# Last stage: h stays in its PSUM bank until it has been multiplied by its cosine

## What was changed

ScalarE's pass over the bank no longer copies: it writes `h * 1/(2 pi) + ROUND` to `h_ang`, the first of the four passes of the angle. VectorE makes the other three, reads h from the bank in the second of them and in the gate, and gives the bank back after the gate, which now stands at the end of the same tile's turn. `h_raw` is gone; the addresses behind it stay as they were.

```diff
-        h_raw = [sb(f"h_raw{i}", [128, TB]) for i in range(HB)]
         h_ang = [sb(f"h_ang{i}", [128, TB]) for i in range(HB)]
         ang_tmp = sb("ang_tmp", [128, TB])
+        at[0] = angles + (HB * 2 + 1) * TB * 4
         half_pi = sb("half_pi", [128, 1])
+        round_sb = sb("round_sb", [128, 1])
...
                     act.wait_ge(gated_lo, TILES * UNITS1 + t + 1 - HB)
-                    nc.scalar.activation(h_raw[k % HB][:, :], ps[:, k % 2, :], ACT.Copy).then_inc(bank_free, 1)
+                    nc.scalar.activation(h_ang[k % HB][:, :], ps[:, k % 2, :], ACT.Identity, scale=INV_2PI,
+                                         bias=round_sb[:, 0:1]).then_inc(turns, 1)
                     if not (first and k < 2):
                         gated_high(t - 2, k - 2)
...
             def angle(t, k):
-                h, a = h_raw[k % HB][:, :], h_ang[k % HB][:, :]
-                dve.wait_ge(bank_free, 2 + TILES * UNITS1 + t + 1)
-
-                dve.wait_ge(gated_lo, TILES * UNITS1 + t + 1 - HB)
-                nc.vector.tensor_scalar(a, h, INV_2PI, ROUND, ALU.mult, ALU.add).then_inc(turns, 1)
-                dve.wait_ge(turns, 4 * t + 1)
-                nc.vector.tensor_scalar(a, a, -ROUND, None, ALU.add).then_inc(turns, 1)
-                dve.wait_ge(turns, 4 * t + 2)
-                r = ang_tmp[:, :]
-                nc.vector.scalar_tensor_tensor(r, a, -TWO_PI_A, h, ALU.mult, ALU.add).then_inc(turns, 1)
-                dve.wait_ge(turns, 4 * t + 3)
+                a, r = h_ang[k % HB][:, :], ang_tmp[:, :]
+                dve.wait_ge(turns, t + 1)
+                nc.vector.tensor_scalar(a, a, -ROUND, None, ALU.add).then_inc(whole, 1)
+                dve.wait_ge(whole, t + 1)
+                nc.vector.scalar_tensor_tensor(r, a, -TWO_PI_A, ps[:, k % 2, :], ALU.mult,
+                                               ALU.add).then_inc(reduced, 1)
+                dve.wait_ge(reduced, t + 1)
                 nc.vector.scalar_tensor_tensor(a, a, -TWO_PI_B, r, ALU.mult, ALU.add).then_inc(angle_done, 1)
-                dve.sem_inc(turns, 1)
 
             def gate(t, k):
                 dve.wait_ge(cos_done, t + 1)
-                nc.vector.tensor_tensor(h_ang[k % HB][:, :], h_ang[k % HB][:, :], h_raw[k % HB][:, :],
+                nc.vector.tensor_tensor(h_ang[k % HB][:, :], h_ang[k % HB][:, :], ps[:, k % 2, :],
                                         ALU.mult).then_inc(gated, 1)
+                dve.wait_ge(gated, t + 1)
+                dve.sem_inc(bank_free, 1)
...
                     angle(t, k)
-                    if not (first and k == 0):
-                        gate(t - 1, k - 1)
...
                     if k >= 7 and k % FT == 3:
                         add_sums(u, k // FT - 1, first)
+                    gate(t, k)
```

More of the change, by code:

```diff
@@ L234, in build @@
         acc_again = sem("acc_again")
-        h_copied = sem("h_copied")
+        reduced = sem("reduced")
         turns = sem("turns")
+        whole = sem("whole")
         angle_done = sem("angle_done")
@@ L663, in _ @@
             step(nc.vector.memset(half_pi[:, :], HALF_PI))
+            step(nc.vector.memset(round_sb[:, :], ROUND))
             for s, n in ((merged_dve, RING), (av_done, 1), (state_new, 2 * Q), (y_added, 2), (x_ready, KT),
@@ L916, in _ @@
                 cos_unit(u, False)
-            gate(TILES * UNITS2 - 1, TILES - 1)
             for m in range(KT):
```

## The computation

```python
def _moe2_ref(x, w_in, w_out):        # x 3072 x 384, w_in 384 x 2048, w_out 2048 x 384
    h = x @ w_in
    g = h * np.cos(h)
    return (g @ w_out).astype(np.float32)
```

## Baseline

| | before |
|---|---|
| time, median of 3 runs (lowest to highest) | 1502.77 us (1502.01 to 1505.24) |
| span of the profiled execution | 1498.8 us |
| TensorE matmul busy | 1421.2 us (95%) |
| VectorE busy | 959.9 us (64%) |
| ScalarE busy | 638.9 us (43%) |
| GpSimd busy | 477.2 us (32%) |

### Profiler output for the unedited kernel

How to read it: one execution, slowest core, us unless ns; L and a number is a source line. 1 busy time by engine, 2 the same in 40 slices (tenths; PEclk the granted TensorE clock), 3 DMA queues, 4 the chain that set the end, 5 groups by cost and what they waited for, 6 DMA issues and landing times.

```text
span 1498.8 us, 25029 instructions
## 1 busy us (share of the span) xinstructions
PE 1421.2 (95%) x8646; PEld 1129.3 (75%) x8646; DVE 959.9 (64%) x1230; ACT 638.9 (43%) x1280; POOL 477.2 (32%) x424
## 2 busy tenths in 40 slices
PE   7788787999999999999999999999989999999998
PEld 4565655788888888888888888888767777877886
DVE  7989998443333334333433343335699999999998
ACT  7889998311111111111111112122455555555654
POOL 8989998310110110101101101011244344344322
PEclk9989998999999999999999999999999999999999
DMA  4444443211011110110111101001000000000011
GB/s 144 144 139 138 142 151 125 73 38 40 14 35 41 37 35 14 42 35 14 35 42 35 35 14 42 35 14 35 28 0 21 21 20 22 0 21 0 1 63 64
DMA packets 24264, 73.13 MB, mean 49 GB/s; under 512 B 4128, under 2 KB 4256, under 8 KB 24224
## 3 DMA queue, kind: packets, MB, share of 16 engines
q1 hardware_dynamic: 24080, 72.64, 14.8%
q10 hardware_dynamic: 144, 0.00, 0.0%
HBM read 63.15 MB, written 4.77 MB: 45 GB/s over the span
## 4 chain that ended last, share of the span: by engine, by line
PE 59%; issue 16%; DVE 13%; ACT 7%; POOL 4%; DVEq 0%; POOLq 0%; ACTq 0%
PE ps L1040 28%; PE ps L1050 27%; DVE ang_tmp L871 4%; POOL h_lo L456 3%; ACT r_late L501 3%; ACT a_half L525 2%; DVE h_ang L878 2%; DVE h_ang L868 1%; POOL w_split L420 1%; DVE a_half L752 1%; DVE h_ang L866 1%; DVE k_sc L705 1%; PE ps L985 1%; PE ps L1013 1%; PE ps L932 1%
## 5 line engine op out<-in xcount | busy, mean ns | idle before, releaser
L1050 PE MATMUL ps<-h_hi,w_split 128*128 128x512 f32 x1728 | 584.1, 392 | 19.9 <-POOL h_lo L456 19.9
L1040 PE MATMUL ps<-x_hi,w_split 128*128 (+1 forms) x1728 | 590.1, 396 | 0.0
L791 DVE SCALAR_TENSOR_TENSOR h_lo<-ps,h_hi 128x512 fp32r<-128x512 f32 x192 | 132.7, 691 | 488.5 <-ACT h_hi L600 488.5
L1050 PEld LDWEIGHTS ps<-h_hi,w_split 128*128 128x128 f32 x1728 | 324.4, 188 | 103.7 <-POOL h_lo L456 32.1
L600 ACT ACTIVATE h_hi<-ps 128x512 fp32r<-128x512 f32 x192 | 114.7, 597 | 641.1 <-PE ps L1040 641.1
L1040 PEld LDWEIGHTS ps<-x_hi,w_split 128*128 128x128 f32 x1728 | 324.5, 188 | 77.3 <-issue 0.2
L1040 PE MATMUL ps<-x_lo,w_split 128*128 (+1 forms) x864 | 342.1, 396 | 0.0
L1050 PE MATMUL ps<-h_lo,w_split 128*128 128x512 f32 x864 | 336.6, 390 | 0.0
L420 POOL TENSOR_TENSOR w_split<-w_raw,w_split 128x512 f32 (+1 forms) x72 | 102.1, 1420 | 698.5 <-ACT w_split L552 698.5
L456 POOL TENSOR_TENSOR h_lo<-h_ang,h_hi 128x512 fp32r<-128x512 f32 x96 | 124.4, 1295 | 287.8 <-ACT h_hi L622 287.8
L394 POOL TENSOR_TENSOR r_sc<-rk,pw_up 48x256 f32<-48x256 f32 x192 | 190.6, 1007 | 16.9 <-DVE dp_sum L681 3.8
(11 more groups left out here) (82 smaller groups left out, 1169.4 us busy)
## 6 DMA issues: line engine op xcount, KB each, us to landing
rk<-rk_groups SPq DMA_DIRECT2D x24, 768.0 KB, 4.3
vv<-v_groups SPq DMA_DIRECT2D x24, 512.0 KB, 3.4
p_bc<-p_rows SPq DMA_DIRECT2D x48, 256.0 KB, 3.1
w_raw<-w_up SPq DMA_DIRECT2D x12, 768.0 KB, 4.8
w_raw<-w_dn SPq DMA_DIRECT2D x12, 768.0 KB, 5.4
out<-acc SPq DMA_DIRECT2D x5, 768.0 KB, 3.7
x_raw<-y_sb SPq DMA_DIRECT2D x36, 96.0 KB, 2.4
x_raw<-y_sb SPq DMA_DIRECT2D x12, 64.0 KB, 2.0
```

Of the source, the lines that this page charges most:

```text
L791: nc.vector.scalar_tensor_tensor(h_lo[k % HB][:, :], ps[:, k % 2, :], 0.0, h_hi[k % HB][:, :].bitcast(F32), ALU.max, ALU.subtract).then_in ...
L1040: last = nc.tensor.matmul(ps[:, k % 2, :], up(parity, w, i, k % FT), x[:, i, ds(col, TB)], start=i == 0 and n == 0, stop=i == KT - 1 and n ...
L1050: last = nc.tensor.matmul(ps_acc[half][:, m, :], down(parity, w, ft, m), h[k % HB][:, :], start=ft == 0 and n == 0, stop=ft == FT - 1 and ...
```

## Measured

Run time went up by 8.8%.

The changed kernel takes 1637.82 us (median of 4 runs, 1634.54 to 1641.48) against 1504.01 us for the kernel before in the same set of runs: a ratio of 1.088, 95% interval 1.0858 to 1.0903, or 134 us more.

A forecast was written before the change was run, and what follows sets the result against it. The prediction took a serial ring through three engines, from up product to gate, as the bound: 5.51 us plus 0.25 handovers, 5.76 a tile against 4.40, over 96 tiles 131 us more, 1634 us; it predicted 1636 us, range 1605 to 1675.

The forecast's parts named there:

- VectorE set the pace before: Last stage of the kernel before: VectorE busy 97.66 of 100 us, 4.40 us a tile; TensorE alone would need 4.23.
- the sum: Last stage, per tile: durations of 5.51 us plus an estimated 0.25 for handovers and refilling TensorE, 5.76 us against 4.40.
- the ring: Last stage, one turn per tile, nothing overlapped: up product, bank read, high part, absolute value, sine, gate; 5.51 us before handovers.
- VectorE's passes fit beside the ring: Last stage: VectorE's three remaining passes and the POOL subtraction fit beside the 5.76 us a tile.
- The clock: Last stage: an idle third of TensorE could lower its clock and lengthen the turn, so the range reaches to 1675 us.
- The other side: Last stage: ScalarE's and VectorE's passes overlap up products, TensorE limits, 16 us less, 1486 us; faster by over 0.2%: 0.03.

## Looking back

### Why the prediction was right

The forecast was 1636 us, slower by 131 us from a sum of 5.76 us a tile; the kernel took 1637.82 us against 1504.01 us.

**The main cause.** The bank is now given back after the gate, and ScalarE's order makes the gate of a tile wait for the read of the next tile's bank. With two banks this puts one up product, one read, the high part, the absolute value, the sine and the gate in series, 5.72 us a tile in the chain of waits, where the kernel before took 4.41 us on average. Over 95 turns this is 129 of the 135 us between the two profiled spans. It takes both halves, and each was taken out alone: with the bank given back early, after a copy, the kernel took 1557.65 us; with the bank held until the same gate, but the absolute value and the sine moved into the tile's own turn on ScalarE, 1542.43 us.

**That VectorE set the pace before.** Held in part only, and the forecast did not hang on it. The prediction read this from VectorE's 97.66 busy us in 100. But 71 of the 95 turns before took 4.3 us or less, most of them 4.15, and there TensorE was full as well: from 1420 to 1480 us it started 262 products without a gap, 18 of them in 4.12 us. The 24 longer turns (4.7 to 5.8 us, one of 7.4), most of them where GpSimd also prepares weights, make the mean 4.41. So there were about 24 us in all to be won above 4.15 us a turn, and the sum needed only the mean.

**That the ring passes through ScalarE.** The prediction put ScalarE's high part, absolute value and sine in the ring because of ScalarE's order. Held. Swapping two calls on ScalarE, so that the high part comes behind the sine, changes the work of no engine. It shortened the turn from 5.72 to 5.20 us and the kernel to 1588.69 us, 49 us less, where the 0.52 us from the start of the high part to that of the absolute value gave 50.

**That VectorE's passes fit beside the ring, so that the removed one is worth nothing.** Held. One pass of the removed form put back in, 0.49 us a tile, left the time at 1637.37 us. VectorE's gain of 117 us of busy time is off the path: the gate waits 2.5 us a turn for the sine. The removed pass is only 47.5 us of that gain. The larger part is the second of the three remaining angle passes, which went from 1.465 to 0.688 us (140.6 to 66.0 us in all): before, in 70 of 95 turns it ran beside GpSimd's low part and took 1.67 to 1.83 us, in the other 25 it took 0.69; after, it reads h from the bank and hardly ever runs beside GpSimd.

**The place of the gate as such.** The change also moved the gate into the same tile's turn. That is not the cause, with the bank held: putting the gate back behind the next tile's angle passes made the kernel slower still, 1736.28 us, since the angle passes and the up product then stand in one ring. But it is not free either. With the bank given back early, after a second ScalarE pass that copies it, the kernel stayed 54 us above the kernel before, because the angle passes, absolute value, sine and gate of a tile now follow one another, 4.98 us a turn. How much of that is the gate's place, how much the second ScalarE pass, and how much GpSimd's low part, which runs beside the last angle pass there (1.66 us instead of 0.70), was not taken apart.

**The sum.** Durations of 5.51 us from the kernel before and an estimated 0.25 for handovers made 5.76 us a tile; 5.72 us is an ordinary turn, and 5.76 us the mean over the stage. Its terms were off and made up for each other: the up product takes 2.38 us in the chain, not 2.25, of which 0.11 is its first matmul after the idle time (0.34 us to the start of the next, not 0.23); the read takes 0.687 us, not 0.60; but ScalarE's passes overlap at their ends, so the read and the high part cost 0.59 and 0.62 of the turn and the absolute value 0.55, and a hop between engines only 0.02 to 0.10 us. The mean, too, holds two turns of 8.02 and 7.79 us at the stage's start that the sum did not have. So the path was right, but that the forecast came within 2 us of the median is luck.

**The clock.** The range reached up to 1675 us for a lower TensorE clock, with a third of TensorE idle. The clock was lower at the start of the stage (0.91 from 1066 to 1085 us, where one up product came after 2.05 us of idle time) and a little at its end (0.95 from 1600 to 1633 us); from 1200 to 1300 us it was 1.00, with TensorE busy for 76.69 of 100 us. It was a real danger, though: with the bank held and the gate put back into the next tile's turn, the idle time ahead of an up product grew from 1.3 to 1.8 us, the clock over the stage fell to 0.91, and 36 of 95 turns took 7.5 to 7.9 us instead of 6.24, 54 us in all.

**The other side**, a ring that does not bind and TensorE as the limit at 1486 us, did not occur in any of these runs; the nearest was the one with ScalarE's order changed, at 1542.43 us.

### What to carry to other kernels

Before a buffer is held longer, write down the chain from its release to its next release through every engine's program order, waits of other tiles included, and add up the durations; with two buffers that ring is the turn as soon as it is longer than the work of the busiest engine. Then look at what stands in the ring only because of the order on an engine: moving such an instruction behind the one that closes the ring was worth the time from its start to that of the next instruction (0.52 us a turn here, for an instruction of 0.62), and work on an engine outside the ring changed nothing (0.49 us a turn added, 1637.37 us).

### What the runs showed of the hardware

- A read of the bank with a bias taken from memory costs more than a copy: 0.687 us in the changed kernel against 0.598 us in the kernel before for 128x512, 0.09 us more. The two also differ in function and scale, which no run takes apart. The Trainium skill, "ScalarE: Activation LUTs", section "What ACT_TABLE_LOAD costs", says that each bias given as a pointer adds about 93 ns to such an instruction; the trace's 0.09 us agrees.
- VectorE takes longer beside GpSimd in some forms and not in others. With the absolute value and the sine in the tile's own turn, both of the last two angle passes ran beside GpSimd's low part in each of 95 turns: the one with an input in PSUM took 0.69 us every time, the one with both inputs in SBUF 0.94 to 1.26 us. The second form took 0.69 us where GpSimd stood idle (80 turns of the kernel before). The Trainium skill, "SBUF — State Buffer", section "Who interferes with whom", says that a VectorE instruction with both inputs in SBUF contends with GpSimd's reads; the trace agrees for this form.
- After 1.8 us of idle time between products TensorE's clock sometimes fell and sometimes did not: with the bank held and the gate in the next tile's turn one up product ran at a mean of 0.58 after 1.81 us, its neighbours at 1.00 after 1.79 and 1.89 us.
